# Order of the token mix, of the token differences and of two loads in an attention and feed-forward kernel

**Profile.** How to read it: one execution, slowest core, us unless ns; L and a number is a source line. 1 busy time by engine, 2 the same in 40 slices (tenths; PEclk the granted TensorE clock), 3 DMA queues, 4 the chain that set the end, 5 groups by cost and what they waited for, 6 DMA issues and landing times.

```text
span 660.1 us, 12945 instructions
## 1 busy us (share of the span) xinstructions
PE 650.6 (99%) x4218; PEld 608.8 (92%) x4218; DVE 468.3 (71%) x819; ACT 418.0 (63%) x884; POOL 285.6 (43%) x339
## 2 busy tenths in 40 slices
PE   8899999999999999999999999999999999999998
PEld 8799999999999999989999899999999999999986
DVE  7899999999999987864444765444543478767565
ACT  7788888888888787754444454355443347556554
POOL 3556666555566343265555555777754100000000
PEclk9999999999999999999999999999999999999999
DMA  5765544555553321011222222111221212222322
GB/s 138 178 157 142 128 124 120 132 143 150 145 136 102 90 96 49 17 49 65 71 76 80 67 71 71 65 65 65 64 65 33 67 46 65 65 65 64 129 81 95
DMA packets 36238, 59.85 MB, mean 91 GB/s; under 512 B 7968, under 2 KB 14336, under 8 KB 36192
## 3 DMA queue, kind: packets, MB, share of 16 engines
q1 hardware_dynamic: 35968, 59.03, 32.0%
q10 hardware_dynamic: 224, 0.23, 0.1%
HBM read 36.72 MB, written 4.62 MB: 63 GB/s over the span
## 4 chain that ended last, share of the span: by engine, by line
PE 90%; DVE 5%; DMA 2%; issue 2%; ACT 1%; SPq 0%; DVEq 0%; ACTq 0%
PE psum L1720 20%; PE psum L1690 16%; PE psum L1612 10%; PE psum L1578 10%; PE psum L1590 9%; PE psum L1652 9%; PE psum L1738 8%; PE psum L1553 3%; DMA rawA<-in_moe_w_in 2%; PE psum L1762 2%; PE psum L1623 2%; PE psum L1533 1%; DVE neg_max L1179 1%; DVE k_A L1419 1%; DVE x L1382 1%
## 5 line engine op out<-in xcount | busy, mean ns | idle before, releaser
L1190 DVE TENSOR_TENSOR probs_T_lo<-psum,probs_T_hi 128x384 fp32r<-128x384 f32 x192 | 97.4, 548 | 4.4 <-ACT probs_T_hi L789 4.4
L1179 DVE TENSOR_REDUCE neg_max<-psum 128x1 f32<-128x768 f32 x96 | 91.3, 952 | 9.1 <-PE psum L1578 6.1
L779 ACT ACTIVATE probs<-psum,neg_max 128x768 f32<-128x768 f32 x96 | 87.6, 913 | 5.3 <-DVE neg_max L1179 4.6
L1590 PE MATMUL psum<-identity,probs 128*128 128x128 f32 x576 | 79.4, 274 | 2.4 <-DVE probs_T_lo L1190 2.4
L1612 PE MATMUL psum<-probs_T_hi,v_parts 128*128 128x256 f32 x288 | 79.2, 305 | 0.0
L701 POOL TENSOR_TENSOR k_B<-rawB,q_B 128x512 fp32r<-128x512 f32 x32 | 42.4, 1325 | 70.2 <-ACT q_B L859 70.2
L1612 PE MATMUL psum<-probs_T_lo,v_parts 128*128 128x256 f32 x288 | 72.3, 281 | 0.0
L1578 PE MATMUL psum<-k_A,q_A 128*128 128x512 f32 x192 | 69.9, 367 | 0.9 <-issue 0.5
L1590 PEld LDWEIGHTS psum<-identity,probs 128*128 128x128 f32 x576 | 65.3, 140 | 3.8 <-issue 3.2
L1578 PE MATMUL psum<-k_B,q_B 80*128 80x512 f32 x192 | 60.7, 340 | 0.0
L789 ACT CAST probs_T_hi<-psum 128x384 fp32r<-128x384 f32 x96 | 46.0, 479 | 22.4 <-PE psum L1590 21.4
(11 more groups left out here) (232 smaller groups left out, 1867.5 us busy)
## 6 DMA issues: line engine op xcount, KB each, us to landing
rawB<-in_moe_w_ch SPq DMA_DIRECT2D x32, 256.0 KB, 2.6
k_A<-qk_hi SPq DMA_DIRECT2D x30, 192.0 KB, 4.3
rawA<-in_moe_w_ch SPq DMA_DIRECT2D x16, 256.0 KB, 3.0
qk_raw<-in_moe_w_ch SPq DMA_DIRECT2D x16, 256.0 KB, 3.2
rawA<-in_moe_w_in SPq DMA_DIRECT2D x16, 256.0 KB, 3.0
rawB<-in_moe_w_out SPq DMA_DIRECT2D x16, 256.0 KB, 2.7
qk_raw<-in_q SPq DMA_DIRECT2D x16, 192.0 KB, 3.2
v_raw<-in_v SPq DMA_DIRECT2D x16, 192.0 KB, 2.4
```

Of the source, the lines that this page charges most:

```text
L779: nc.scalar.activation(probs[s][:], psum[:, s * 2 * BANK:s * 2 * BANK + S], ACT.Exp, bias=neg_max[:, i % 4:i % 4 + 1], scale=1.0, accum_ou ...
L1179: nc.vector.tensor_reduce(neg_max[:, i % 4:i % 4 + 1], psum[:, s:s + S], AX.X, ALU.max, negate=True).then_inc(maxed, 1)
L1190: nc.vector.tensor_tensor(lo[:, t0:t1, cols], bank(b, (t1 - t0) * P).rearrange("p (t n) -> p t n", n=P), hi[:, t0:t1, cols].bitcast(F32), ...
L1590: last = nc.tensor.transpose(psum[:, at:at + P], probs[i % 2][:, t * P:(t + 1) * P], identity[:])
```

**Timings so far.**

| | before |
|---|---|
| median of 3 executions | 662.92 us (661.9 to 663.62) |
| profiled execution, its own time | 661.96 us |
| its span in the trace | 660.1 us |
| PE busy | 650.6 us (99%), 4218 matmuls |
| DVE / ACT / POOL busy | 468.3 / 418.0 / 285.6 us |
| granted TensorE clock, mean | 1.00 |

**Computes.**

```python
# attention, B=2, H=8, S=768, D=64, 16 clusters
mask = q_assign[:, :, :, None] == k_assign[:, :, None, :]      # argmax of the cosine to the centroids
scores = np.where(mask, scale * q @ k.T, -1e9)
x = softmax(scores) @ v                                        # to [B, S, 512]
# token mix of rank 32, and the first feed-forward block, 512 -> 2048 -> 512
h = x.transpose(0, 2, 1) @ U @ V
u = x + h.transpose(0, 2, 1)
x = u + np.maximum(u @ w_ch1, 0) @ w_ch2
# second block, 512 -> 1024 -> 512, three taps along the tokens
h = np.maximum(x @ w_in, 0)
out = (h * sigmoid(conv(h, conv_w))) @ w_out
```

**Modification.** ScalarE rounds row i - 1 into `act_hi` after it has copied out row i and taken the ranks of step i + 1; up to now it rounded row i there. In steps 5 to 7 it catches up. VectorE's own order of `sum_low` and `act_lo` stays. The four token differences are made one step of the mix sooner each, the last one inside the mix, and batch 0 turns them into high and low parts in the order in which the products use them. In the first head, the third tile's maximum comes ahead of marking the best cluster, and the choice of rank comes behind the first tile's low halves. In the second block the weights of tile n + 2 are asked for where those of tile n were.

```diff
@@ -408,7 +408,7 @@
         A1, A21, A22, S1, S2, S3, S4 = 0, 2, 3, 4, 5, 2, 6
         PREPARED = ((A1, 2), (S2, 1), (S1, 1), (S3, 1), (A22, 1), (S4, 1))
         SUM_OF = {S1: 0, S2: 1, S3: 2, S4: 3}
-        T_ORDER = ((0, 0), (0, 1), (1, 1), (1, 0)), ((1, 1), (0, 0), (0, 1), (1, 0))
+        T_ORDER = ((1, 1), (0, 0), (0, 1), (1, 0))
 
         def A_source(q, k):
 
@@ -530,8 +530,10 @@
                 load_B(2 * q)
                 load_B(2 * q + 1)
             for n in range(N2):
-                if n >= 2:
-                    load_A(n)
+                if n == 0:
+                    load_A(2)
+                if 0 < n < N2 - 2:
+                    load_A(n + 2)
                 load_taps(n)
                 load_B(BASE + n)
                 if FF2 + 4 <= n < FF2 + 4 + NT // 2:
@@ -860,8 +862,8 @@
 
             def high_T(b, k):
 
-                i, j = T_ORDER[b][k]
-                act.wait_ge(T_summed, KT * (b + 1) if b else k + 1)
+                i, j = T_ORDER[k]
+                act.wait_ge(T_summed, KT * b + (KT if b else max(k + 1, 3)))
                 if b:
                     act.wait_ge(product, nth_product(PAIRS * b - 1, 3 + k))
                 else:
@@ -1026,8 +1028,9 @@
                                    mix_slot(i)[:, :, :, 0:P]).then_inc(x_joined, 1)
                 if 0 < i < NX - 1:
                     take_low(i + 1)
-                act.wait_ge(x_joined, i + 1)
-                nc.scalar.copy(act_hi[:, b, c, :], X_row(b, c)).then_inc(mix_hi, 1)
+                for done in range(i - 1 if 0 < i < UP_AT else i, i + 1 if i + 1 >= UP_AT else i):
+                    act.wait_ge(x_joined, done + 1)
+                    nc.scalar.copy(act_hi[:, done // KT, done % KT, :], X_row(done // KT, done % KT)).then_inc(mix_hi, 1)
                 if i + 1 == UP_AT:
                     high_B(1)
                 if i + 1 == UP_AT:
@@ -1292,13 +1295,14 @@
             max_tile(1, 1)
             add_sims(1, 1)
             find_best(1)
-            mark_best(1)
             for n in range(3):
                 max_tile(n + 2, n + 2)
                 if n == 0:
-                    choose_rank(1)
+                    mark_best(1)
                 low_probs(n, n, n // 2, 0)
                 low_probs(n, n, n // 2, 1)
+                if n == 0:
+                    choose_rank(1)
             period(0, 0, True)
             period(0, 1, True)
             with dve.Fori(1, NH // 2 - 1) as g:
@@ -1321,7 +1325,7 @@
                                                        hid_hi[0][:, half].bitcast(F32), ALU.max, ALU.subtract
                                                        ).then_inc(block_lo, 1)
                         if i == 0:
-                            sum_T(0, range(1))
+                            sum_T(0, range(1, 2))
                 else:
                     dve.wait_ge(block_hi, 4 * q + 2 * t + 2)
                     at = q % 2 * 2 + t
@@ -1427,11 +1431,13 @@
                 dve.wait_ge(mix_hi, i + 1)
                 nc.vector.tensor_tensor(act_lo[:, b, c, :], X_row(b, c), act_hi[:, b, c, :].bitcast(F32),
                                         ALU.subtract).then_inc(mix_lo, 1)
+                if i == KT:
+                    sum_T(0, range(1))
                 if i + 1 == UP_AT:
                     tile(0, 0)
-                    sum_T(0, range(1, 2))
+                    sum_T(0, range(2, 3))
                 if i == UP_AT:
-                    sum_T(0, range(2, 3))
+                    sum_T(0, range(3, 4))
 
             def total_up(b, at):
                 dve.wait_ge(down_done, at)
@@ -1456,7 +1462,6 @@
             low_T(0, 0)
             low_T(0, 1)
             low_T(0, 2)
-            sum_T(0, range(3, 4))
             low_T(0, 3)
             for q in range(1, NQ):
                 few = q + 1 == NQ or plain(q + 1)
@@ -1684,7 +1689,7 @@
                 for what, n in after:
                     pe.wait_ge(what, nth_joined(q, n))
                 if q in (1, PAIRS) and k in (2, 3, 4, 5):
-                    pe.wait_ge(T_lo_done, KT * b + (k - 1 if b else (3, 1, 2, 4)[k - 2]))
+                    pe.wait_ge(T_lo_done, KT * b + k - 1)
                 for c in range(2):
                     for i, (wl, al) in enumerate(((0, 0), (0, 1), (1, 0))):
                         last = nc.tensor.matmul(bank(at, HALF), A_blocks(wl, first)[:, c, :], operand(al)[:, c, :],
```

**Effect.** About level: a run takes 0.40% more time than it did.

The changed kernel takes 665.02 us (664.3 to 665.43), against 662.18 us (661.4 to 663.62) for the kernel before beside it: a ratio of 1.0040, with a 95% interval of 1.0028 to 1.0051. It is slower by 2.8 us.

A forecast was written before the change was run, and what follows sets the result against it. TensorE, busy 650.6 of 660.1 us and running in program order, was taken to bound the kernel. From 662.9 us, head -0.2, mix +3.7 and join -0.6 gave 665.8 us, between 664.0 and 667.2.

The forecast's parts named there:

- The mix: Token mix: the whole ring becomes one step's work, about 3.2 us against TensorE's 2.1 us; a loss of 3.7 us.
- The up-projection's wait: Second up-projection, behind the token mix: the prediction gave it no term and no size.
- The join: Feed-forward, first block product: TensorE's 0.58 us loss goes with all token differences done earlier; a gain of 0.6 us.
- The head: Head of attention: TensorE's 1.60 us wait shortens, but choosing the rank comes later; a gain of 0.2 us, at most 1.6.
- The up weights: Feed-forward: the up weights loaded ahead remove no wait of TensorE; no term in the sum.

**Why the prediction was right.**

The main cause is the late rounding in the token mix. Alone in the kernel before it makes it slower by 3.4 us (665.04 against 661.61 us); taken out of the changed kernel, it turns a loss of 2.8 us into a gain of 1.5 us (660.10 us).

- **The mix, forecast as a loss of 3.7 us, was right in mechanism and nearly in size.** VectorE works in order: sum of step i + 2, low part of row i, sum of step i + 3. The low part needs the row's rounding. By rounding a row only after ScalarE has taken the ranks of step i + 2, the change closed a ring: the next sum waits for the low part, that for the rounding, that for the ranks, those for TensorE's transpose, and that for the last sum. I had added up 3.2 us for a turn; it takes 3.11 us, where TensorE's own work takes 2.1. The transposes slip by 0.43 us at the first step and 1.01 to 1.03 at each of the next three (257.71 to 258.13 before the ring, 266.63 to 270.54 behind it): 3.5 us. The first step slips less because the kernel before had a wait of 0.28 us for the ranks there, which late rounding removes. With VectorE's low part one row later as well, so that no sum stands behind it, the late rounding stayed and the loss vanished: 660.61 us, transposes 2.10 us apart.
- **The up-projection's wait was missed.** The forecast put down nothing for it. With the low parts late, the first token difference among them on VectorE, and one rounding of the ranks slowed from 0.20 to 0.91 us beside GpSimd, TensorE waited 0.35 us for the first hidden tile's low half. That cost 0.6 us: from the transpose ahead of it to the first block product it took 5.27 us (276.05 to 281.32) instead of 4.68 (272.08 to 276.76). With the late rounding alone it took 4.68 us, and with the rounding put back as well, though either kernel has such a slowed instruction on VectorE (1.17 us); so it takes the late rounding and the earlier differences together. That the slowed rounding is needed too was not tried.
- **The join, forecast as a gain of 0.6 us, came, and somewhat larger.** Before, VectorE's first sum of block products (the join) stood behind the last token difference and its low part, and TensorE was idle for 0.58 us. That is gone in every kernel with the earlier differences. The two products around it took 2.90 us before, from start to start (284.11 to 287.01), and take 2.10 us after (288.66 to 290.76), so that 0.8 us went there; I had counted the idle time alone. The other kernels agree: 2.91 and 2.92 us in those with the old differences, 2.09 and 2.10 us in those with the new. No run had the differences alone, so that size rests on the traces.
- **The head, forecast as a gain of 0.2 us, can't be told from nothing:** alone it measured a ratio of 1.0002 (0.9993 to 1.0011). The reason given was right: the 1.60 us wait fell to 0.51 us, and TensorE then waited 0.91 us for the clusters, since the choice of rank had moved behind two low halves. In the traces that stretch, from the third tile's scores to the turning of the fourth tile, is 0.34 us shorter.
- **The up weights were said to remove no wait.** That was slightly off. Between 600 and 640 us TensorE stood idle for 0.15 us in the kernel before, for 0.22 us with the new head alone and for 0.70 us with the late rounding alone, and not at all in the three kernels with the earlier loads. From one down-projection to the next (618.81 to 627.38 us before, 617.22 to 625.49 with the loads and without the late rounding) it is 8.27 instead of 8.57 us. In its place these three have a wait of about 0.18 us at the last down-projection (655.83 us in the changed kernel). Up to there, from 618.81 to 652.51 us in the kernel before, it took 33.7 us, 33.8 and 34.2 us in the two others with the old loads, and 33.3 us in all three with the new: a gain of about 0.4 us by the traces. The loads alone were not run.

The sum was 665.8 us from a start of 662.9; the measured step was 2.8 us where 2.9 was forecast. That it came so close is partly chance. The two profiled executions hold the same 4218 matmuls in the same order, so the lag of the changed kernel can be read from start to start: 0.39 us ahead of anything that was changed (16.25 and 16.64 us), 0.42 ahead of the ring in the mix (257.71, 258.13), 3.91 behind it (266.63, 270.54), 4.56 behind the up-projections (276.76, 281.32), 3.75 behind the join (287.01, 290.76) and 3.32 at the last down-projection (652.51, 655.83). So the head gave nothing there instead of 0.2 us, the mix took 3.5 us instead of 3.7, the up-projections took 0.6 us that had been left out, and the join and the loads gave 0.8 and 0.4 us instead of 0.6 and nothing; these errors nearly cancel.

One thing in the first head bears on why the new order helps there at all. In the kernel before, marking the best cluster held VectorE for 1.59 us, until 18.42, while GpSimd worked on `qk_lo` from 16.38 to 18.21; with the new order it ran behind GpSimd's instruction and took 0.35 us. The Trainium skill, page "SBUF — State Buffer", section "Who interferes with whom", says that a VectorE instruction with two SBUF inputs contends with a GpSimd instruction that reads SBUF, that the port pair which they share is an exclusive lock, and that the order of issue decides who blocks. The trace agrees: the instruction that came second, at 16.83 us, ended 0.21 us behind GpSimd's, and it took 1.59 us against 0.35 us without GpSimd beside it.

**What to carry to other kernels.**

When an instruction is moved one step later in a pipeline over several engines, write down the ring that runs through it: the producer, each engine's next instruction in program order, and back. If the ring now closes within one step, its whole length is the step's time, here 3.11 us instead of 2.1; move every stage behind it by the same step (here the low part too), or move none. And count for a wait of TensorE more than its idle time. Matmuls in a row overlap by the starts and ends that the trace gives them (in the kernel before, a transpose started at 260.35 us while those ahead of it ran to 260.52), and a wait loses that overlap as well: 0.81 us of idle time cost 1.01 us a step in the mix, 0.58 us cost 0.80 at the join, 0.35 us cost 0.60 at the up-projection.

**What the hardware showed that I had not expected.**

In two of the profiled executions (the changed kernel, and the one with the low part late as well) TensorE ran a stretch of the first head at half its granted clock. In the execution after, by windows (us from:to, length, then PE, PEld, DVE, ACT and POOL busy, PEclk, DMA share, GB/s):

```profile
14.00:16.00 2.00, 1.97 (x16) 1.65 (x14) 2.00 (x3) 1.36 (x2) 1.94 (x1) 1.00 0.03 6
16.00:17.00 1.00, 0.54 (x4) 0.42 (x4) 0.97 (x3) 1.00 (x3) 0.92 (x2) 1.00 0.95 237
17.00:18.00 1.00, 1.00 (x6) 0.91 (x5) 0.20 (x2) 0.38 (x2) 1.00 (x1) 0.50 0.93 298
...
19.00:20.00 1.00, 1.00 (x5) 0.81 (x4) 0.92 (x3) 0.84 (x3) 0.60 (x1) 0.50 1.02 221
...
21.00:22.00 1.00, 0.88 (x6) 0.59 (x4) 1.00 (x3) 1.00 (x3) 0.73 (x2) 1.00 1.04 215
```

The granted clock is 0.50, the 1.2 GHz level, from 17 to 20 us, and back at 1.00 after 21. Before it fell TensorE had been busy for 1.97 us of the stretch from 14 to 16 and 0.54 us of that from 16 to 17, with one wait of 0.46 us. The six transposes at 17.75 took 1.48 us there, 0.82 us at full clock. In the head the loss is partly hidden, as TensorE then waits less, for the clusters 0.67 instead of 0.91 us: from the third tile's scores to the turning of the fourth tile it takes 7.81 us (16.64 to 24.45), against 7.26 us with the same order at full clock. In the other of the two, at 0.50 from 18 to 21 us, it is hidden altogether: 7.25 us (16.67 to 23.92).

The profiled execution after has a mean clock of 0.997. Executions of the kernel with the rounding put back took 660.87 and 661.02 us at that mean clock, and 660.0 to 660.1 us at 1.00 (one at 0.999 took 660.65). It is not the change that brings it: 12 of the 27 executions of the kernel before beside the experiments had a mean clock of 0.996 or 0.997 too, and took 661.7 us in the median, against 661.35 us at 1.00. With the head's new order alone it was 662.1 us (5 executions at 0.997) and 661.0 us (6 at 1.00). So the new order may gain 0.3 us at full clock and lose about as much otherwise, which its median of 661.90 us hides; as the executions were sorted afterwards, this is a hint and not shown. What sets the lower clock off is open; it wasn't tried, and where it fell in the executions without a trace isn't known.
